# Token blocks of 480 and 512 tokens in place of twelve of 502, and an identity matrix made twice

**Profile.** The page is one execution under the profiler, slowest core; times in us unless marked ns, Lnnn a source line. Parts: engine busy times, 40 slices in busy tenths (PEclk is TensorE's granted clock), DMA queues, the critical chain, the costliest instruction groups (busy, mean ns, idle before and its releaser), DMA issues.

```text
span 2192.2 us, 27816 instructions
## 1 busy us (share of the span) xinstructions
PE 2177.0 (99%) x9653; PEld 1814.5 (83%) x9653; DVE 1419.4 (65%) x2143; ACT 1309.9 (60%) x2202; POOL 316.8 (14%) x471
## 2 busy tenths in 40 slices
PE   9999999999999999999999999999999999999999
PEld 8788888888878888888888888888888888888887
DVE  5676666666766656666557777777776665666654
ACT  5676666665765555555557656666676555555554
POOL 0432121221660000000044000000066000000000
PEclk9999999999999999999999999999999999999999
DMA  9101211111110010110111101101111001011000
GB/s 310 40 20 58 67 39 67 53 63 62 44 63 29 10 38 1 38 38 1 62 39 53 38 1 38 38 1 38 58 44 62 34 5 38 1 38 38 1 20 19
DMA packets 56795, 93.58 MB, mean 43 GB/s; under 512 B 4432, under 2 KB 40528, under 8 KB 56656
## 3 DMA queue, kind: packets, MB, share of 16 engines
q1 hardware_dynamic: 56656, 91.82, 12.4%
HBM read 67.14 MB, written 24.66 MB: 42 GB/s over the span
## 4 chain that ended last, share of the span: by engine, by line
PE 97%; DMA 1%; POOL 1%; ACT 1%; DVE 0%; issue 0%; SPq 0%; ACTq 0%; DVEq 0%
PE ring L340 50%; PE acc L340 41%; PE acc L522 2%; PE ring L522 2%; PE ring L587 1%; DMA raw<-x_kept 1%; PE acc L587 0%; PE acc L546 0%; POOL w L482 0%; DMA qk_raw<-k 0%; ACT out_sb L959 0%; POOL wo L490 0%; DVE stmp L1147 0%; DVE work L1182 0%; ACT w L804 0%
## 5 line engine op out<-in xcount | busy, mean ns | idle before, releaser
L340 PE MATMUL ring<-xp,w 128*128 128x502 f32 x5040 | 1277.1, 388 | 2.7 <-DVE work L1182 2.6
L340 PEld LDWEIGHTS ring<-xp,w 128*128 128x128 f32 x5040 | 947.5, 188 | 190.1 <-DVE work L1182 3.9
L340 PE MATMUL acc<-gp,wo 128*128 128x502 f32 x4032 | 1050.5, 390 | 0.7 <-DVE gp L1233 0.3
L340 PEld LDWEIGHTS acc<-gp,wo 128*128 128x128 f32 x4032 | 757.9, 188 | 158.5 <-DVE gp L1228 1.3
L1182 DVE TENSOR_TENSOR work<-ring,work 128x502 f32<-128x502 f32 x240 | 163.3, 681 | 258.7 <-PE ring L340 257.0
L937 ACT ACTIVATE gp<-work 128x502 fp32r<-128x502 f32 x144 | 90.0, 625 | 328.0 <-DVE work L1208 328.0
L1174 DVE TENSOR_TENSOR ring<-ring,work 128x502 f32<-128x502 f32 x240 | 165.3, 689 | 169.5 <-PE ring L340 168.1
L1228 DVE TENSOR_TENSOR gp<-work,gp 128x502 fp32r<-128x502 f32 x240 | 168.1, 700 | 101.1 <-ACT gp L937 92.0
L1233 DVE TENSOR_TENSOR gp<-work,gp 128x502 fp32r<-128x502 f32 x240 | 165.7, 691 | 103.3 <-ACT gp L945 103.3
L868 ACT ACTIVATE work<-ring 128x502 f32<-128x502 f32 x240 | 141.2, 588 | 112.3 <-PE ring L340 110.8
L862 ACT ACTIVATE ring<-ring 128x502 f32<-128x502 f32 x240 | 137.5, 573 | 19.8 <-PE ring L340 1.1
(11 more groups left out here) (100 smaller groups left out, 1594.9 us busy)
## 6 DMA issues: line engine op xcount, KB each, us to landing
raw<-v_t SPq DMA_DIRECT2D x24, 502.0 KB, 5.1
x_kept<-out_sb SPq DMA_DIRECT2D x24, 502.0 KB, 3.0
raw<-x_kept SPq DMA_DIRECT2D x24, 502.0 KB, 5.0
out_t<-out_sb SPq DMA_DIRECT2D x22, 502.0 KB, 3.3
wo_raw<-w_out SPq DMA_DIRECT2D x28, 256.0 KB, 3.1
qk_raw<-q SPq DMA_DIRECT2D x24, 256.0 KB, 2.6
qk_raw<-k SPq DMA_DIRECT2D x24, 256.0 KB, 2.9
qk_raw<-q SPq DMA_DIRECT2D x15, 384.0 KB, 3.7
```

Source lines behind the costliest of these rows:

```text
L340: ins = nc.tensor.matmul(out, w[c][a], x[c][d], start=first and n == 0, stop=last and n == len(terms) - 1, skip_group_check=True)
```

**Timings so far.**

| what | before |
|---|---|
| median of 3 runs | 2194.9 us (2192.22 to 2196.16) |
| the profiled execution, its own time | 2194.7 us |
| its span in the profile | 2192.2 us |
| TensorE busy (PE) | 2177.0 us, 99% |
| VectorE busy (DVE) | 1419.4 us, 65% |
| ScalarE busy (ACT) | 1309.9 us, 60% |
| GpSimd busy (POOL) | 316.8 us, 14% |
| granted TensorE clock, mean | 0.997 |
| chain that ended last | PE 97%, DMA 1%, POOL 1%, ACT 1% |

**Reference program.**

```python
# q, k, v: (2, 6016, 256) float32
qn = q / (norm(q, axis=1) + 1e-06)
kn = k / (norm(k, axis=1) + 1e-06)
s = kn.transpose(0, 2, 1) @ qn / tau
a = exp(s - s.max(-1)); a /= a.sum(-1) + 1e-09
x = (v @ a).reshape(12032, 256)
h = x @ w_in                        # 256 -> 2048
x = (h - tanh(h)) @ w_out           # 2048 -> 256
x = ((1 / (1 + exp(-(x @ w_gate)))) * (x @ w_val)) @ w2_out   # 256 -> 1536 -> 256
```

**Modification.** The six pairs of a batch get the widths 480, 512, 512, 512, 512 and 480, and 2 x 3008 = 6016 tokens are covered exactly. Every operation on tokens takes the width of its pair, and the rows of the buffers are 512 elements (2048 B) long, where `raw`, `stmp`, `work` and `out_sb` had rows of 502. In place of the one identity matrix in the constants there are two: the first lies in `gp` and is made at the start as before, the second lies in a row of `work` that layer B doesn't use, and GpSimd makes it at quad 0 of the second pair of layer B of the first batch. The core of the diff:

```diff
-    N = (SEQ // PER_BATCH + 3) // 4 * 4 - 2
-    OVERLAP = PER_BATCH * N - SEQ
+    WIDTHS = (480, 512, 512, 512, 512, 480)
+    N = max(WIDTHS)
...
-                    quads.append(Quad(len(quads), ph, b, i, n, QUADS[ph], pair, hidden))
+                    quads.append(Quad(len(quads), ph, b, i, n, QUADS[ph], pair, hidden, WIDTHS[i]))
...
-        ROW = N * 4
+        ROW = LINE * 4
...
-        xp = at("xp", [P, 11, 2, LINE], F32R, XP)[:, :, :, 0:N]
+        xp = at("xp", [P, 11, 2, LINE], F32R, XP)
...
-        gp = at("gp", [P, 4, 2, LINE], F32R, GP)[:, :, :, 0:N]
+        gp = at("gp", [P, 4, 2, LINE], F32R, GP)
...
-        ident = at("ident", [P, P], F32, CONST + 2048)
+        ident = (at("ident0", [P, P], F32, GP), at("ident1", [P, P], F32, WORK + ROW))
...
-            return (ring[:, 0 if s % 2 == 0 else 2, 0:N], ring[:, 1, 0:N], ring[:, 2 if s % 2 == 0 else 0, 0:N])
+            w = quads[s].w
+            return (ring[:, 0 if s % 2 == 0 else 2, 0:w], ring[:, 1, 0:w], ring[:, 2 if s % 2 == 0 else 0, 0:w])
...
-            return b * SEQ + n * N - (OVERLAP if n == PER_BATCH - 1 else 0)
+            i, t = divmod(n, 2)
+            return b * SEQ + 2 * sum(WIDTHS[0:i]) + t * WIDTHS[i]
...
-                        sp.dma_start(raw[:, t, :, :], v_v[:, :, bass.ds(token0(n), N)]).then_inc(raw_loaded, 16)
+                        sp.dma_start(raw[:, t, :, 0:w], v_v[:, :, bass.ds(token0(n), w)]).then_inc(raw_loaded, 16)
...
+            def second_ident():
+
+                pool.wait_ge(hi21_done, hidden_before(at_quad[0, "B", 0, 0].s))
+                pool.wait_ge(lo21_done, hidden_before(at_quad[0, "B", 0, 0].s))
+                pool.memset(ident[1][:, :], 0.0).then_inc(consts_set, 1)
+                pool.wait_ge(consts_set, 4)
+                pool.affine_select(out=ident[1][:, :], in_=ident[1][:, :], compare_op=ALU.not_equal, fill=1.0, base=0,
+                                   pattern=[[-1, P]], channel_multiplier=1).then_inc(consts_set, 1)
...
+                if Q.s == CHAIN[0]:
+                    second_ident()
...
-                x = xp[:, place_x(Q.g, c), :, :]
+                x = xp[:, place_x(Q.g, c), :, 0:Q.w]
...
-                    ins = products(acc[:, t, n, 0:N], [(w[:, HI], w[:, LO])], [(gp[:, g, HI], gp[:, g, LO])], first, last)
+                    ins = products(acc[:, t, n, 0:Q.w], [(w[:, HI], w[:, LO])], [(gp[:, g, HI, 0:Q.w], gp[:, g, LO, 0:Q.w])], first,
+                                   last)
...
-                A.activation(out_sb[:, t, :, :], acc[:, t, :, 0:N], ACT.Copy).then_inc(evacuated[t], 1)
+                A.activation(out_sb[:, t, :, 0:last.w], acc[:, t, :, 0:last.w], ACT.Copy).then_inc(evacuated[t], 1)
...
-                V.tensor_tensor(work[:, WH, :], banks(Q.s)[0], work[:, W5, :], ALU.add).then_inc(c22_made, 1)
+                V.tensor_tensor(work[:, WH, 0:Q.w], banks(Q.s)[0], work[:, W5, 0:Q.w], ALU.add).then_inc(c22_made, 1)
```

More of the change, by code:

```diff
@@ L4 @@
 from contextlib import ExitStack
-Quad = namedtuple("Quad", "s ph b i q nq g hidden")
+Quad = namedtuple("Quad", "s ph b i q nq g hidden w")
 def attention_moe_kernel(nc, q, k, v_t, tau, w_in, w_out, w_gate, w_val, w2_out, out_t):
@@ L42, in attention_moe_kernel @@
     QUADS = {"A": FH // 2, "B": FP}
-    assert CK == 2 and 0 <= OVERLAP < N <= 512 and N % 2 == 0
+    assert CK == 2 and N <= 512 and len(WIDTHS) == PAIRS and 2 * sum(WIDTHS) == SEQ
     assert T == G * (GROUPS - 1) + 2 == G1 * (GROUPS1 - 1) + 1
@@ L61, in attention_moe_kernel, with width @@
     at_quad = {(x.b, x.ph, x.i, x.q): x for x in quads}
+    def width(g):
+        return WIDTHS[g % PAIRS]
     def hidden_before(s):
@@ L113, in attention_moe_kernel @@
         s_sb = at("s_sb", [P, CK, C], F32, CONST)
-        ident = at("ident", [P, P], F32, CONST + 2048)
[L115 to L120, removed]
+        ones = at("ones", [P, P], F32, CONST + 2048)
+        norm = at("norm", [P, 2, CK], F32, CONST + 2560)
+        norm_x = at("norm_x", [P, 2, CK], F32, CONST + 2592)
+        stat = at("stat", [P, 3, CK], F32, CONST + 2624)
+        warm = at("warm", [P, 1], F32, CONST + 2656)
+        tau_sb = at("tau_sb", [P, 1], F32, CONST + 2688)
+        ident = (at("ident0", [P, P], F32, GP), at("ident1", [P, P], F32, WORK + ROW))
         QK_SLOTS = 4
@@ L355, in load_raw @@
                 b, ph, i = layer(g)
+                w = width(g)
                 if g > 0:
@@ L368, in store @@
                 n = b * PER_BATCH + 2 * i + t
+                w = width(g)
                 sp.wait_ge(evacuated[t], g + 1)
                 if ph == "A":
-                    sp.dma_start(x2_kept[:, n, :, :], out_sb[:, t, :, :]).then_inc(stored[t], 16)
+                    sp.dma_start(x2_kept[:, n, :, 0:w], out_sb[:, t, :, 0:w]).then_inc(stored[t], 16)
                 else:
-                    skip = OVERLAP if n % PER_BATCH == PER_BATCH - 1 else 0
-                    sp.dma_start(out_v[:, :, bass.ds(token0(n) + skip, N - skip)], out_sb[:, t, :, skip:N])\
+                    sp.dma_start(out_v[:, :, bass.ds(token0(n), w)], out_sb[:, t, :, 0:w])\
                       .then_inc(stored[t], 16)
@@ L454, in _ @@
             pool.memset(ones[:, :], 1.0).then_inc(consts_set, 1)
-            pool.memset(ident[:, :], 0.0).then_inc(consts_set, 1)
+            pool.memset(ident[0][:, :], 0.0).then_inc(consts_set, 1)
             pool.memset(sq_acc0[:, :, :, :], 0.0).then_inc(acc_cleared, 1)
             pool.wait_ge(consts_set, 2)
-            pool.affine_select(out=ident[:, :], in_=ident[:, :], compare_op=ALU.not_equal, fill=1.0, base=0,
+            pool.affine_select(out=ident[0][:, :], in_=ident[0][:, :], compare_op=ALU.not_equal, fill=1.0, base=0,
                                pattern=[[-1, P]], channel_multiplier=1).then_inc(consts_set, 1)
             pool.memset(sq_acc1[:, :, :, :], 0.0).then_inc(qk1_acc_done, 4)
+            def second_ident():
[5 more added lines that the diff above has]
+                                   pattern=[[-1, P]], channel_multiplier=1).then_inc(consts_set, 1)
             def combine7(b, ph, n):
@@ L567, in transposes @@
                 pe.wait_ge(exp_done, CK * (b + 1))
+                pe.wait_ge(consts_set, 3 + 2 * b)
                 for kc in range(CK):
@@ L570, in transposes @@
                         ins = nc.tensor.transpose(to[:, kc * C + m * P:kc * C + (m + 1) * P],
-                                                  s_sb[:, m, kc * P:(kc + 1) * P], ident[:, :])
+                                                  s_sb[:, m, kc * P:(kc + 1) * P], ident[b][:, :])
                 ins.then_inc(at_ready, 1)
@@ L694, in _ @@
             pe.wait_ge(x_lo_done, 1)
-            nc.tensor.matmul(banks(0)[2], xp[:, 0, HI, 0:P], xp[:, 0, HI, :], start=True, stop=True,
+            nc.tensor.matmul(banks(0)[2], xp[:, 0, HI, 0:P], xp[:, 0, HI, 0:WIDTHS[0]], start=True, stop=True,
                              skip_group_check=True)
@@ L836, in x_hi @@
             def x_hi(g, c):
+                w = width(g)
                 if c in (0, 1, 6):
                     act.wait_ge(raw_loaded, 32 * (g + 1))
-                    src = raw[:, c // 6, c if c < 2 else 1, :]
+                    src = raw[:, c // 6, c if c < 2 else 1, 0:w]
                 else:
                     act.wait_ge(sums_made, 4 * g + (1, 2, 4, 3)[c - 2])
-                    src = stmp[:, (0, 1, 1, 0)[c - 2], :]
+                    src = stmp[:, (0, 1, 1, 0)[c - 2], 0:w]
                 if g == 1 and c == 3:
@@ L851, in x_hi @@
                     act.wait_ge(c21_done, last.s + 1)
-                A.activation(xp[:, place_x(g, c), HI, :], src, ACT.Copy).then_inc(x_hi_done, 1)
+                A.activation(xp[:, place_x(g, c), HI, 0:w], src, ACT.Copy).then_inc(x_hi_done, 1)
             def seed(Q):
@@ L867, in keep_m5 @@
                     act.wait_ge(c22_made, Q.s)
-                A.activation(work[:, W5, :], banks(Q.s)[1], ACT.Copy).then_inc(m5_kept, 1)
+                A.activation(work[:, W5, 0:Q.w], banks(Q.s)[1], ACT.Copy).then_inc(m5_kept, 1)
             def tanh11(Q):
@@ L873, in tanh11 @@
                     act.wait_ge(lo11_done, Q.hidden)
-                A.activation(work[:, W11, :], banks(Q.s)[2], ACT.Tanh).then_inc(act11_done, 1)
+                A.activation(work[:, W11, 0:Q.w], banks(Q.s)[2], ACT.Tanh).then_inc(act11_done, 1)
             def tanh12(Q):
@@ L879, in tanh12 @@
                     act.wait_ge(lo12_done, Q.s)
-                A.activation(work[:, W12, :], banks(Q.s)[1], ACT.Tanh).then_inc(act12_done, 1)
+                A.activation(work[:, W12, 0:Q.w], banks(Q.s)[1], ACT.Tanh).then_inc(act12_done, 1)
             def tanh22(Q):
@@ L885, in tanh22 @@
                     act.wait_ge(lo22_done, Q.s)
-                A.activation(work[:, W22, :], work[:, WH, :], ACT.Tanh).then_inc(act22_done, 1)
+                A.activation(work[:, W22, 0:Q.w], work[:, WH, 0:Q.w], ACT.Tanh).then_inc(act22_done, 1)
             def tanh21(Q):
@@ L891, in tanh21 @@
```

(63 more changed lines are left out.)

2 lines of the change are left out of this document (1 added, 1 removed).

**Predicted.** The prediction took TensorE to bound the kernel: 2194.9 us less 2.6 for fewer columns in the steady stretches and 0.3 at the end and first pair gives 2192.0 us, 8 times in 10 between 2186.5 and 2196.0.

**Outcome.** Faster: a run takes 0.9% less time than it did.

The changed kernel takes 2174.68 us (median of 4 runs, 2174.04 to 2175.89), against 2195.03 us before (2192.22 to 2196.16). The ratio is 0.991, with a 95% interval of 0.9893 to 0.9927. The forecast of 2192.0 us, within 2186.5 to 2196.0, lies 17 us too high.

What follows compares the result with a forecast made beforehand.

Steps and rivals of the forecast that it cites:

- TensorE bounds the kernel; its products run back to back.: Wherever the change acts: TensorE's matmuls fill 2177.0 of 2192.2 us, almost all in 9072 products of 502 columns.
- The steady stretches give about 2.6 us: TensorE's products: mean width falls from 502 to 501.33, 6048 columns go, saving 2.5 to 2.7 us.
- the 226 ns: Average start-to-start time forecast from TensorE's rows for a 502-column product, read as 223 to 228 ns each.
- the fixed cost that the term took: Per product: the rest of 226 ns beyond one column per cycle of 2.4 GHz, unchanged by width; saving then 2.5 us.
- All engines scale alike within a pair; no new wait.: Inside each pair: all engines' work follows the pair's width, so no new wait was expected there.
- The rival of a missed buffer in the wide quads: 160 wide quads, vector work 2% longer: each misses a buffer by some 0.05 us, 8 us, ending near 2200 us.
- The end and the first pair give 0.3 us.: Last pair, 480 wide: shorter eviction and some five element-wise links save about 0.2 us; first pair saves about as little.
- The second identity: nothing.: Made on GpSimd, 14% busy, two pairs' quads before its reader: costs nothing.
- The rival to the fast side, that 502 is handled as 512: TensorE's products: 480 and 512 save some 10 columns each, 4.4 ns x 9072 = 40 us, about 2155 us; chance 5%.

**Why the prediction was wrong.**

The main cause of the measured 20.4 us is a side effect of the longer buffer rows. TensorE's operands in SBUF (`w7`, `wo`, `xp`) begin 128 bytes past a multiple of 256. `gp`, the operand with the hidden tiles, began at a multiple of 256 before, because the buffers ahead of it had rows of 2008 bytes. With rows of 2048 bytes it fell on 128 past one, like the others. In the kernel before, with its twelve blocks of 502 and nothing edited but 128 bytes added to the base of `gp` and of what lies behind it, the time was 2174.5 us, against 2196.0 us beside it and 2174.7 us for the whole change. The changed kernel with the same 128 bytes added, so that `gp` disagreed again, took 2199.9 us, and with every buffer moved by 128 bytes, so that all agreed, 2173.7 us.

- **"TensorE bounds the kernel; its products run back to back."** Right. TensorE is busy for 99% of the span before and after, its waits in the products are 3 to 4 us, and the gain is pace times count: 225.8 - 223.4 = 2.4 ns for each of 9072 products, 21.8 us, against 20.4 measured.
- **"The steady stretches give about 2.6 us", by 0.42 to 0.45 ns for each of 6048 columns.** This is the step that failed, in both ways. It took the 226 ns for a function of the width alone, so that only columns could move it; the address of an operand moved it by 4.3 ns for the products of `gp` and by 0.9 ns for those of `xp` between them. And the term itself measured as nothing: with agreeing bases, 502-wide products have a pace of 223.4 ns and the mix of 480 and 512 (216.7 and 226.8) has 223.4 ns as well. The time above width / 2.4 isn't the fixed cost that the term took: it is 14.2 ns at 502, 13.5 at 512 and 16.7 at 480, and in the mix that eats the 0.28 ns of columns. The kernel before with the 128 bytes added, 2174.5 us, and the changed one, 2174.7 us, can't be told apart.
- **"All engines scale alike within a pair; no new wait."** Right. Idle time in the products went from 3.4 to 4.3 us. The rival of a missed buffer in the wide quads, 8 us, didn't happen.
- **"The end and the first pair give 0.3 us."** The end's links fell by hundredths of a microsecond each, as forecast: the eviction from 1.01 to 0.97 us. Of the first pair nothing can be seen beside the clock, which was 0.84 in place of 0.90 between 50 and 100 us in the profiled execution: its first product started 1.8 us later, at 69.0 in place of 67.2 us.
- **"The second identity: nothing."** Right, as far as it can be seen: GpSimd's busy time went from 316.8 to 319.9 us, and TensorE never waits for it.
- **The rival to the fast side, that 502 is handled as 512.** It had the right clue, that the 226 ns lie 17 ns above 502 / 2.4, and the wrong cause. With the changed kernel's layout and widths of 502 and 498, 502 columns took 223.4 ns, while 498 took 226.6. With six widths in one kernel, the pace didn't rise with the width: 504 took 226.8 and 510 226.9, 496 took 223.4.

What the rows of before could have told: the products of `gp` and of `xp` have the same shape, and in TensorE's timeline six of the one took 1.37 us from start to start and six of the other 1.35 (start, duration, kind, count):

```profile
1252.46 1.53 PE L340 MATMUL acc<-gp,wo 128*128 128x502 f32 x6
1253.83 1.51 PE L340 MATMUL ring<-xp,w 128*128 128x502 f32 x6
1255.18 1.53 PE L340 MATMUL acc<-gp,wo 128*128 128x502 f32 x6
```

Over the trace it is 227.7 against 224.3 ns. The same shape at two paces, with no wait in between, asks for what differs: the tiles they read, their weights, and the PSUM banks they write. It was averaged away into "about 226 ns".

The Trainium skill, page "SBUF — State Buffer", section "Operand start alignment", asks that an operand start at a multiple of its element size, and calls that a matter of legality, not speed. All bases here meet it, and still 128 bytes were worth 22 us in the one kernel and 25 in the other.

Still open: why two operands that disagree modulo 256 bytes cost time. No run tells whether the partner of `gp` that counts is `wo`, which is loaded as weights between its products, or `xp`, which is read in the products around them. The trace of the changed kernel with the 128 bytes added narrows it. A run of six products of `gp` stays slow to its end, 231.9 ns each in its first three and 232.0 in its last three, though no product of `xp` is near these. A run of nine of `xp` recovers: 231.5, 229.0 and then 226.7 ns, the pace with agreement. So the slowing belongs to the products of `gp` and lasts for some of `xp` behind them, which speaks for `wo`; but no run moved `wo` or `xp` alone. Nor was a difference other than 128 bytes tried. That the distances repeat from quad to quad points to TensorE's own sequence of reads rather than to other engines, but that is argued, not shown.

**What to carry to other kernels.**

Where TensorE is busy all the time, compare the start-to-start pace of products of the same shape that read different tiles; if they differ without a wait, look at the base addresses of the operands. Give all of TensorE's operands in SBUF the same residue modulo 256 bytes (here it was worth 1%, for one constant, in the split float32 products of this kernel), and note that a change of any buffer's size ahead of them moves it. When a change of sizes brings more than its arithmetic, test the layout alone before crediting the sizes.

**What the runs showed of the hardware.**

- With `gp` 128 bytes apart from TensorE's other operands modulo 256, the stream of split float32 products is slower by 1.1% (502 columns, 225.8 in place of 223.4 ns) and 1.7% (512 columns, 230.7 in place of 226.8), and hardly at 480 (217.2 in place of 216.7).
- With agreeing bases the pace isn't proportional to the width: from 496 to 512 columns it lies between 223.3 and 227.5 ns, with 502 at 223.4 and 498 at 226.6. It sits 13 to 21 ns above width / 2.4. Below that it falls again: 216.7 at 480, 204.1 at 448.
- With agreeing bases, the distances at 512 columns are 226 or 227 ns in 97% of cases; in steady stretches those at 480 alternate between 212 to 213 and 220 to 221, and those at 502 go 220, 222, 223, 228, over and over to within a nanosecond.
- Records of 256 columns of float32 operands that aren't split follow each other in 215.5 ns in the same traces. The Trainium skill, page "TensorE: Matmul & The Clock Gate", section "Wait — 56ns, not 53.3ns?", gives columns / 2.4 + 2.5 ns for warm back-to-back matmuls, 215.7 ns at 512 columns. The trace's products of 512 columns in the split form take 226.8 ns, 11 ns more than that, and the measurement decides for this kernel.
